# Expert tiles: hidden activations turned by transposing DMAs instead of by TensorE

**Profiler page.** The page is one execution under the profiler, slowest core; times in us unless marked ns, Lnnn a source line. Parts: engine busy times, 40 slices in busy tenths (PEclk is TensorE's granted clock), DMA queues, the critical chain, the costliest instruction groups (busy, mean ns, idle before and its releaser), DMA issues.

```text
span 999.2 us, 21674 instructions
## 1 busy us (share of the span) xinstructions
PE 990.3 (99%) x5854; PEld 854.5 (86%) x5855; DVE 403.2 (40%) x803; ACT 424.7 (43%) x727; POOL 204.7 (20%) x198
## 2 busy tenths in 40 slices
PE   9999999999999999999999999999999999999997
PEld 8889998998998998989888888888888888888886
DVE  3666632433433424446563222242366364222222
ACT  2247755555555555567522222232365453222221
POOL 4540000020110200200343222222222232222222
PEclk9999999999999999999999999999999999999999
DMA  9963440000000000053216222243266452212211
GB/s 304 298 221 127 153 174 1 1 32 1 1 32 0 0 31 0 32 191 127 86 52 221 67 63 63 68 159 118 88 242 249 136 178 61 74 55 63 63 44 35
DMA packets 48379, 97.66 MB, mean 98 GB/s; under 512 B 19389, under 2 KB 24893, under 8 KB 44224
## 3 DMA queue, kind: packets, MB, share of 16 engines
q1 hardware_dynamic: 25536, 68.59, 19.9%
q0 software_dynamic: 10992, 27.84, 8.9%
q10 hardware_dynamic: 11808, 0.68, 0.8%
HBM read 81.31 MB, written 20.37 MB: 102 GB/s over the span
## 4 chain that ended last, share of the span: by engine, by line
PE 97%; issue 1%; DVE 1%; ACTq 0%; ACT 0%; DMA 0%; DVEq 0%; POOL 0%; POOLq 0%
PE bank L822 28%; PE bank L824 28%; PE bank L823 28%; PE bank L968 3%; PE bank L719 2%; PE bank L914 2%; PE bank L730 2%; PE bank L745 1%; PE bank L872 1%; PE bank L782 1%; PE bank L700 1%; PE bank L879 0%; DMA square<-c_sq 0%; DVE sco L1356 0%; PE bank L685 0%
## 5 line engine op out<-in xcount | busy, mean ns | idle before, releaser
L822 PE MATMUL bank<-ew,xgT_hi 128*128 (+1 forms) x328 | 131.5, 401 | 0.0
L822 PE MATMUL bank<-xs_hi,mw 128*128 128x384 f32 x384 | 129.9, 338 | 0.0
L824 PE MATMUL bank<-xs_hi,mw 128*128 128x384 f32 x384 | 129.5, 337 | 0.0
L823 PE MATMUL bank<-xs_lo,mw 128*128 128x384 f32 x384 | 129.0, 336 | 0.0
L822 PE MATMUL bank<-ew,hT_hi 128*128 (+1 forms) x320 | 128.3, 401 | 0.2 <-DVE hT_lo L1638 0.2
L824 PE MATMUL bank<-ew,xgT_lo 128*128 (+1 forms) x328 | 128.1, 391 | 0.0
L823 PE MATMUL bank<-ew,xgT_hi 128*128 (+1 forms) x328 | 127.9, 390 | 0.0
L824 PE MATMUL bank<-ew,hT_lo 128*128 (+1 forms) x320 | 125.1, 391 | 0.0
L823 PE MATMUL bank<-ew,hT_hi 128*128 (+1 forms) x320 | 124.9, 390 | 0.0
L822 PE MATMUL bank<-mw,g_hi 128*128 128x512 f32 x288 | 114.6, 398 | 0.0
L824 PE MATMUL bank<-mw,g_lo 128*128 128x512 f32 x288 | 113.7, 395 | 0.0
(11 more groups left out here) (229 smaller groups left out, 1694.7 us busy)
## 6 DMA issues: line engine op xcount, KB each, us to landing
raw<-w_ex SPq DMA_DIRECT2D x32, 1024.0 KB, 4.8
stage<-w_ff SPq DMA_DIRECT2D x16, 512.0 KB, 3.3
out<-blank SPq DMA_DIRECT2D x3, 1536.0 KB, 11.2
x_rows<-x2sb SPq DMA_DIRECT2D x6, 768.0 KB, 3.6
kbuf<-kN SPq DMA_DIRECT2D x16, 256.0 KB, 5.2
vbuf<-vN SPq DMA_DIRECT2D x16, 256.0 KB, 6.0
qbuf<-qT SPq DMA_DIRECT2D x15, 256.0 KB, 5.6
kTd<-kT SPq DMA_DIRECT2D x9, 256.0 KB, 7.0
```

Source lines behind the costliest of these rows:

```text
L822: pe.matmul(o, a_hi, b_hi, start=first, stop=False)
L823: pe.matmul(o, a_hi, b_lo, start=False, stop=False)
L824: return pe.matmul(o, a_lo, b_hi, start=False, stop=last)
```

**Old kernel.**

| what | value |
|---|---|
| median of the runs | 1000.28 us |
| span of the profiled execution | 999.2 us |
| TensorE busy | 990.3 us (99%) |
| VectorE / ScalarE / GpSimd busy | 403.2 / 424.7 / 204.7 us |
| granted TensorE clock, 600 to 980 us | 1.00 of full speed |
| start of one product to that of the next (706.28, 706.51) | 0.23 us |
| chain that ended last: TensorE's share / hidden turns (L968) | 97% / 3% |
| ScalarE over one bank of 512 columns (L1238) | 606 ns |

**Task.**

```python
N, D, E, F = (2304, 512, 8, 1024)
top2 = np.argpartition(-noisy_logits, 2, axis=1)[:, :2]   # two experts of each token
for e in range(E):
    for k in range(2):
        mask = top2[:, k] == e
        h = np.maximum(x[mask] @ w1[e], 0.0)
        out[mask] += top2_w[mask, k, None] * (h @ w2[e])
```

**Patch.** The hidden values of tiles 2 to the one before the last are no longer turned by TensorE. ScalarE copies each bank to SBUF as 16-bit halves, the low halves of 512 values and then the high ones (`flatten`). SyncE issues one transposing DMA for each bank (`turn_hidden`, 256 KB). VectorE puts the halves together again into `joined`, with two strided copies a bank, ScalarE applies ReLU and makes the high part, and VectorE makes the low part in the place of `joined` (which shares memory with `hT_lo`). The first two tiles and the last keep the turn on TensorE. The fetching of weights in the loop moves from SyncE's queue to ScalarE's, one step later. Cut to its core:

```diff
         xg, a = place("xg", [P, 2, D], F32, R_T)
         xgT_hi, a = place("xgT_hi", [P, 2, KT, P], F32R, a)
         xgT_lo, a = place("xgT_lo", [P, 2, KT, P], F32R, a)
+        flat, _ = place("flat", [P, 2, 2, 512], U16, a)
         hid, a = place("hid", [P, F2], F32, a)
         x2T_end, _ = place("x2T_end", [P, TJ, KT, P], F32, a)
         hT_hi, a = place("hT_hi", [P, FT2, P], F32R, a)
+        joined, _ = place("joined", [P, FT2, P], F32, a)
         hT_lo, a = place("hT_lo", [P, FT2, P], F32R, a)
         prev, a = place("prev", [P, 2, D], F32, a)
         ysb, a = place("ysb", [P, 2, D], F32, a)
         assert a <= R_C
+        turned_h, _ = place("turned_h", [P, 2, 2 * KT, P], U16, a)
         hE_hi, a = place("hE_hi", [P, FT2, P], F32R, a)
         hE_lo0, a = place("hE_lo0", [P, FT2 // 2, P], F32R, a)
         hE_lo1, hE_end = place("hE_lo1", [P, FT2 // 2, P], F32R, R_T + 2 * D * 4)
...
             load_weights(0, 0)
             pair = entry(sp, T_PAIR, 0, PAIR_LOW, PAIR_HIGH)
 
-            with sp.Fori(0, pair) as i:
-                for s in range(2):
-                    load_weights(2 * i + s + 1, 0)
-                    load_weights(2 * i + s, 1)
+            prior = entry(sp, T_PRIOR, 0, PAIR_LOW - 1, PAIR_HIGH - 1)
+
+            def turn_hidden(g):
+
+                for h in range(2):
+                    if h == 0:
+                        alone(sp, flat_done, g - TURNED_FROM + 1)
+                    else:
+                        alone(sp, relu_done, g + 1)
+                    alone(sp, hid_joined, 2 * g + h - 1)
+                    sp.dma_start_transpose(turned_h[:, h, :, :], flat[:, h, :, :].rearrange("p t n -> p (t n)")
+                                           ).then_inc(ld_hid[h], 16)
+
+            load_weights(1, 0)
+            load_weights(0, 1)
+            sp.wait_ge(x2_stored, 16 * NCH)
+            turn_hidden(2)
+            turn_hidden(3)
+            with sp.Fori(1, prior) as i:
+                for g in (2 * i + 1, 2 * i + 2):
+                    turn_hidden(g + 1)
 
             alone(sp, sent_y[0], pair * 16 + 16)
             alone(sp, sent_y[1], pair * 16)
...
                 pe.wait_ge(w_lo_done[0], e * 2 + 2)
                 pe.wait_ge(xgT_lo_done, g + 1)
                 at_least(pe, relu_done, g)
-                expert_in_part(s, par, 0, range(KT))
+                expert_in_part(s, par, 0, range(KT)).then_inc(m1_half, 1)
                 expert_in_part(s, par, 1, range(KT)).then_inc(m1_done, 1)
 
             def hidden_transpose(g):
...
 
             def step(i, s, this, after):
                 g = 2 * i + s
-                hidden_transpose(g)
                 expert_in(g + 1, 1 - s, *after)
                 tile_transpose(g + 2, s, i + 2)
                 expert_out(g, *this)
...
             pe.wait_ge(w_lo_done[0], 2)
             pe.wait_ge(xgT_lo_done, 3)
             pe.wait_ge(relu_done, 2)
-            expert_in_part(0, 0, 0, range(KT))
+            expert_in_part(0, 0, 0, range(KT)).then_inc(m1_half, 1)
             pe.wait_ge(tab_done, 1)
             pair = entry(pe, T_PAIR, 0, PAIR_LOW, PAIR_HIGH)
             early = [slot_of(2)]
...
             first, second = slot_of(2 * prior), slot_of(2 * prior + 1)
             step(prior, 0, first, second)
             third = slot_of(2 * prior + 2)
-            hidden_transpose(2 * prior + 1)
             expert_in(2 * prior + 2, 0, *third)
             two = entry(pe, T_TWO, 0, 0, 1)
             fourth = slot_of(2 * prior + 3)
...
             split_tile(1, 1)
             keep_x2(NCH - 1)
 
-            def relu(g):
+            def relu(g, free):
+
                 act.wait_ge(m1_done, g + 1)
-                at_least(act, hT_made, g)
+                act.wait_ge(hT_made, free)
                 nc.scalar.activation(hid[:, 0:512], m1_ps[0], ACT.Relu)
                 nc.scalar.activation(hid[:, 512:1024], m1_ps[1], ACT.Relu).then_inc(relu_done, 1)
 
-            def split_hidden(g, done=0, h_hi=hT_hi):
-
-                act.wait_ge(hT_made, g + 1)
+            def flatten(g, h):
+
+                if h == 0:
+                    act.wait_ge(m1_half, g - TURNED_FROM + 1)
+                else:
+                    act.wait_ge(m1_done, g + 1)
+                if isinstance(g, int) and g == TURNED_FROM:
+                    act.wait_ge(hT_made, TURNED_FROM)
+                nc.scalar.activation(flat[:, h, :, :], m1_ps[h].bitcast(U16).rearrange("p (n t) -> p t n", t=2),
+                                            ACT.Copy).then_inc(relu_done if h else flat_done, 1)
+
+            def split_joined(g):
+
+                for h in range(2):
+                    act.wait_ge(hid_joined, 2 * g + h + 1)
+                    nc.scalar.activation(hT_hi[:, 4 * h:4 * h + 4, :], joined[:, 4 * h:4 * h + 4, :], ACT.Relu
+                                         ).then_inc(hT_hi_done, 1)
+
+            def split_hidden(made, done=0, h_hi=hT_hi):
+
+                act.wait_ge(hT_made, made)
                 if done is not None:
                     at_least(act, m2_done, done)
                 for k in range(2):
...
                         nc.scalar.activation(ew[:, bass.ds(1 - par, 1), 0, w].rearrange("p o n -> p (o n)"),
                                              raw[:, w], ACT.Copy).then_inc(w_hi_done[p], 1)
 
-            def next_tile(i, s):
-                g = 2 * i + s
-                relu(g + 1)
-                split_weights(g, 1)
+            def next_rows(i, s):
 
                 alone(act, sent_y[1 - s], (i + s) * 16)
-                load_meta(act, meta_y, 1 - s, g + 1, ld_my[1 - s])
-
-            def step(i, s):
+                load_meta(act, meta_y, 1 - s, 2 * i + s + 1, ld_my[1 - s])
+
+            def load_weights(g, p):
+
+                for q in range(2):
+                    with act.If(entry2(act, T_LOAD[q], g, 0, 1)):
+                        e = entry(act, T_E, g, 0, E - 3)
+                        expert = entry2(act, T_NEXT, g, 0, E - 1)
+                        alone(act, w_lo_done[p], e * 2 + q + 3)
+                        k = 2 * p + q
+                        act.dma_start(raw[:, k * QUARTER:(k + 1) * QUARTER],
+                                      w_ex[bass.ds(expert * 4 + k, 1), :, :].rearrange("o p n -> (o p) n")
+                                      ).then_inc(ld_raw[p][q], 16)
+
+            def step(i, s, last=False):
 
                 g = 2 * i + s
                 alone(act, got_x[s], i * 16 + 32)
                 load_meta(act, meta_x, s, g + 4, ld_mx[s])
-                split_hidden(g, g)
+                split_joined(g)
+                load_weights(g - 1, 1)
+                if not last:
+                    flatten(g + 1, 0)
                 split_weights(g + 1, 0)
                 split_tile(g + 2, s)
-                next_tile(i, s)
+                if last:
+                    relu(g + 1, TURNED_FROM)
+                else:
+                    flatten(g + 1, 1)
+                split_weights(g, 1)
+                next_rows(i, s)
+                load_weights(g + 1, 0)
 
             def split_second(p, q):
...
             relu_high(0)
             gate_gap(LAST)
             split_second(1, 0)
-            split_hidden(0, 0)
+            split_hidden(1, 0)
             relu_low(1)
             relu_high(1)
             split_tile(2, 0)
             split_second(1, 1)
-            split_hidden(1, 1)
-            relu(2)
+            split_hidden(2, 1)
+            flatten(2, 0)
+            flatten(2, 1)
 
             act.wait_ge(rec_sent, 16 * 2 * TJ * NCH)
             act.wait_ge(tab_done, 1)
...
             alone(act, sent_y[0], 16)
             load_meta(act, meta_y, 0, 2, ld_my[0])
             act.wait_ge(tab2_done, 1)
-            with act.Fori(1, pair) as i:
+            prior = entry(act, T_PRIOR, 0, PAIR_LOW - 1, PAIR_HIGH - 1)
+            load_weights(2, 0)
+            with act.Fori(1, prior) as i:
                 for s in range(2):
                     step(i, s)
-
-            split_hidden(2 * pair, None, hE_hi)
+            step(prior, 0)
+            step(prior, 1, True)
+
+            split_hidden(TURNED_FROM + 1, None, hE_hi)
             with act.If(entry(act, T_TWO, 0, 0, 1)):
                 split_weights(2 * pair + 1, 0)
-                next_tile(pair, 0)
-                split_hidden(2 * pair + 1, 2 * pair)
+                relu(2 * pair + 1, TURNED_FROM + 1)
+                split_weights(2 * pair, 1)
+                next_rows(pair, 0)
+                split_hidden(TURNED_FROM + 2, 2 * pair)
             alone(act, ld_mx[1], pair * 16 + 32)
...
             split_second(0, 1)
             split_tile(3, 1)
             add_output(0, 1, False)
+            dve.sem_inc(hid_joined, 2 * TURNED_FROM)
             split_second(1, 0)
             split_second(1, 1)
...
                         dve.tensor_tensor(part(1), raw[:, w], as32(part(0)), ALU.subtract
                                           ).then_inc(w_lo_done[p], 1)
 
```

(29 more changed lines are left out.)

**After the run.** Slower: a run takes 10.5% more time than it did.

The kernel after takes 1105.89 us (median of four runs, 1104.73 to 1106.85) against 1000.57 before: a ratio of 1.105, 95% interval 1.1035 to 1.1066. The forecast was 970 us.

A forecast was written before the change was run, and what follows sets the result against it. The prediction took TensorE to bound the expert loop: 1000.3 us, less 33 for turns removed from 38 tiles, plus 3 for steps that split weights, gives 970 us. The range was 963 to 993 us.

The forecast's parts named there:

- several tiles of room: Expert loop's weight loads: claimed to have several tiles of slack, so no time was added for them.
- The step that failed: Steps that split weights (2.3 us a quarter on VectorE): flattening and join come later, 3 us added in all.
- The turns hold TensorE for 0.87 us a step, off in 38 steps: Expert loop on TensorE: eight hidden turns cost 0.79 + 0.08 us a step; removing them from 38 tiles saves 33 us.
- Transposing DMAs of 256 KB at plain rates, short enough to hide: Between flattening and join: about 5 us left for the second DMA; 1 MB of weights lands in 4.8 us.
- The rival that was named: Transposing DMAs take 7 us each on one queue, step grows 1.7 us, about 1065 us; chance of slower 0.18.
- Only arithmetic was counted for ScalarE and VectorE: Flattening about 1 us a half; copies, ScalarE pass and subtraction end some 4.5 us in, against 5.9 available.
- The replacement hidden in the weight steps: Hidden values' new route fits within about 11.4 us, the shortened step; steps that split weights add 3 us in all.

**Why the prediction was wrong.**

The prediction had the turns off TensorE's path for 33 us, all of what replaces them hidden but for 3 us, and weight loads with "several tiles of room". It came out at 970 us; the kernel took 1105.9 (1000.6 before).

The step that failed is the price of the steps that handle weights: 3 us in all for what the new work adds to them, and nothing for issuing the weight loads from ScalarE's queue. By the forecast the 17 steps in question would have taken 197 us (209.0 - 17 x 0.87 + 3); they took 308.4.

The main cause is that in the 17 steps that split and fetch expert weights, the change made ScalarE's instruction stream the path. Those steps grew from 209.0 to 308.4 us, 99 of the 105 us. With the loads back on SyncE's queue and all else of the change kept, the kernel took 1021.4 us: what was added to ScalarE's stream for the loads costs 84.5 of the 105 us. Late data is not the reason: from 600 to 1090 us of the kernel after ScalarE's weight copy never waited for a load, and VectorE's join waited 0.6 us for transposing DMAs, while ScalarE stood idle for 129.5 us before ReLU passes that in the end nothing held but its own sequencer. The 84.5 us split as follows, each by a kernel of its own:

| ScalarE's loop holds | time, us |
|---|---|
| no load code | 1021.4 |
| load conditions, never true | 1042.0 and 1042.2 |
| the same, and the loop's code is fetched anew each iteration | 1061.2 |
| loads that run (wait carried by the load), code not fetched anew | 1069.0 |
| the same, and the loop's code is fetched anew each iteration | 1108.8 |
| loads that run and code fetched anew (the kernel after) | 1105.9 |

- **Conditions: 20.6 us.** Each load of a table entry into a register takes ScalarE's sequencer 0.28 us, and its check and branch some more; eight conditions an iteration are evaluated whether or not there is anything to load.
- **Running the loads in ScalarE's order: 27 us alone** (1069.0 - 1042.0), 1.3 us for each of 21 loads. A load's sequence is about 2.6 us, and the ReLU pass of the hidden values stands behind it. Before the change SyncE issued them and had no other work in these steps.
- **Code fetches: 19 us alone, 36.9 us on top of the loads** (39.7 between the two kernels that differ in the code's place alone). Behind the branch that closes ScalarE's loop the kernel after has 17 gaps: 5.1 to 5.5 us in the five iterations that issued a load within some 1.2 us before the branch, 2.4 to 2.7 us in the others, 57 us in all; in the kernel before they are 0.2 us each. They come with packets of 8 KB on an instruction queue, of which the kernel before has none between 560 and 980 us. The longer gaps behind loads fit with the two costing more together (63.9 us) than apart (19.0 + 27.0 = 46.0). That the place of the code decides was shown both ways: leaving out a block ahead of the loop that does nothing removed the fetches (1108.8 to 1069.0 us), and putting one there brought them (1042.2 to 1061.2 us), while eight more instructions inside the loop did not.

This agrees with the Trainium skill, "Runtime: NRT & Kernel Launch", section "Instruction fetch mechanics": the sequencer prefetches its code in order, and a taken branch to a page outside the two that it holds has to wait for a DMA. The page's block size of 16 KiB is not what the packets show: in the run of 1061.2 us 64 of them carried 0.52 MB, 8 KB each; whether two make one block no run here shows.

Step by step:

- **The turns hold TensorE for 0.87 us a step, off in 38 steps: mostly right.** With the loads back on SyncE, steps without weights take 11.58 us against 12.25, a gain of 0.67. Every other step gained the full 0.89 (12.09 to 11.20); those between, one for each turn of the loop of two steps, gained 0.47 (12.42 to 11.95). In the kernel after they take 11.8 (118.2 / 10), as its code fetches eat part of it: conditions alone left them at 11.6, and the same with fetches took 11.8.
- **Transposing DMAs of 256 KB at plain rates, short enough to hide: hidden, as forecast.** A transfer of 256 KB lands in 3.1 us (median; the longest 6.0), and in 3.3 us beside the weights with the loads on SyncE. The rival that was named, 7 us each, did not occur; its time of 1065 us was nearer by luck, as no such wait arose. The Trainium skill, "Advanced Engine Details and Errata", section "X-Bar Transpose (TRN2)", says that transposing DMAs are as fast as regular ones; by the byte the trace does not agree. From 600 to 1090 us of the kernel after they carried 16.79 MB in 19.7% of the DMA engines' time, and the weight loads with little beside them 21.04 MB in 13.5%: 1.8 times the time for each byte, in smaller packets. No wait came of it, as the join waited 0.6 us for them.
- **"Weight loads have several tiles of room": wrong where it mattered.** The trace of before had the answer: all 24 weight splits start between 650 and 841 us, in 17 steps of which most handle weights. There was room for the data, but none in ScalarE's order, and the forecast had no term for that.
- **Only arithmetic was counted for ScalarE and VectorE.** ScalarE's 42% busy share leaves out its sequencer, and no sum was made of table loads, conditions and issues. The 3 us allowed for weight steps were about 111: 99 lost, and 11 of gain by the missing turns (17 x 0.67) used up.
- **The replacement hidden in the weight steps: wrong too, by 20 us against before** (228.9 against 209.0) **and 31 with the lost gain,** without any load on ScalarE. ScalarE used to take the turned values straight from TensorE; now it takes them behind VectorE's join, which stands behind VectorE's weight splits. From one ReLU pass to the next the longest such step took 18.3 us. Moving the join ahead of one split did not help (1031.6 against 1021.4 us); TensorE then waited for weights, 12.2 us in three waits. The cause of the 20 us stays open.
- **The entry was left out: 12 us.** The flattened values of the first such tile were ready at 512.6 and 515.3 us, but SyncE issued their turn at 529.0, behind three weight loads in its program. With the loads on SyncE and that turn put ahead of them, the next tile waited instead, and the time was 5 us longer (1026.5 against 1021.4). So the order of that queue decides which tile waits; an order without the wait was not found.
- **Idle time also costs clock.** The mean granted clock between 655 and 950 us was 0.87; before, where TensorE did not idle, it was 1.00. TensorE's records in that stretch took 215 us where the rate of the undisturbed stretch behind it gives 184: about 31 us by this estimate. What the time would be at a clock of 1.00 is not shown, as TensorE was not the only engine on the path.

**What to carry to other kernels.**

Before work is moved to an engine's queue, list everything that engine's sequencer does in the busiest steps, table loads and branches included, and ask what stands behind it in its order; a busy share of 42% says nothing on that. Look for the steps where rare work comes together instead of spreading it over the average, and put conditional loads on an engine that has nothing else to do. A loop with branches should be looked at for instruction packets at its back edge, since a short block of code ahead of the loop can make them come or go.

**What the runs showed of the hardware.**

- Conditions that are never true cost 20.6 us here: a table load took 0.28 us on ScalarE and 0.31 on VectorE (medians of 281 and 308 ns).
- The branch back to the start of ScalarE's loop costs 0.2 us without a fetch; in the kernel after it costs 2.4 to 2.7 us with one and 5.1 to 5.5 us with one behind a weight load. A loop of 369 instructions (as built) was fetched anew and one of 381 was not; taking a block of two conditional loads out in front of the first, and putting one in front of the second, turned this round.
- A VectorE copy of 512 16-bit values with a stride of two took 451 ns; a ScalarE copy of 1,024 16-bit values from PSUM took 1,021 ns, against 606 for 512 float32.
- The issue of a transposing DMA on SyncE takes 1.23 us (median), and up to 4.0 us in the kernel after, against 0.34 for a plain 1 MB load on ScalarE. By the byte the transposing DMAs took 1.8 times the DMA engines' time of the weight loads (16.79 MB in 19.7%, 21.04 MB in 13.5%).
